# Moving the square root of the expert norms, and four logit blocks, around the last attention pair

### What is the reference?

```python
logits = x @ w_gate                      # layer 1, then assignment in sorted order, cap = N // E
h = np.maximum(x[mask] @ w1[e], 0.0); out[mask] = h @ w2[e]
...
xn = x / (np.linalg.norm(x, axis=-1, keepdims=True) + 1e-06)          # layer 2
en = expert_emb / (np.linalg.norm(expert_emb, axis=-1, keepdims=True) + 1e-06)
logits = xn @ en.T / tau
expert_idx = np.argmax(logits, axis=1)
```

### What was edited?

Four edits. On ACT the square root of the expert norms moves from the end of the last attention pair's step to behind the last two `normalise` calls. On DVE the squares move from ahead of `scales` of pair 14 to ahead of the copies of block 12. On DVE the copies of blocks 13 and 14 move ahead of `scales` of the last pair. On PE the logits of blocks 11 and 12 and the transposes of blocks 13 and 14 move ahead of `attend` of the last pair. In the diff G is 24, EARLY 11, B 4, PPB 4.

```diff
             # ACT, pair_step
                 nc.scalar.activation(sig[:, s, :, :], o_rows[:, s, :, :], ACT.Sigmoid).then_inc(sig_ready, 1)
-                if not more:
-                    act.wait_ge(sqrt_in, 1)
-                    nc.scalar.activation(emb_n[:, 1:2], emb_n[:, 0:1], ACT.Sqrt).then_inc(sqrt_ready, 1)
...
             act.sem_inc(ht_ready, 2)
+            act.wait_ge(sqrt_in, 1)
+            nc.scalar.activation(emb_n[:, 1:2], emb_n[:, 0:1], ACT.Sqrt).then_inc(sqrt_ready, 1)
...
             # DVE, logits_copies
                 routing_constants(g - 3)
+                if g == G // 2:
+                    emb_squares()
                 if g == G // 2 + 3:
                     emb_scale()
...
-            emb_squares()
             scales(B - 1, PPB - 2)
-            for g in range(EARLY, EARLY + 2):
+            for g in range(EARLY, EARLY + 4):
                 logits_copies(g)
             scales(B - 1, PPB - 1)
-            for g in range(EARLY + 2, G):
+            for g in range(EARLY + 4, G):
                 logits_copies(g)
...
             # PE
             logits_of(EARLY - 1, (EARLY - 1) % 2)
+            logits(EARLY)
+            turn1(EARLY + 2)
+            logits(EARLY + 1)
+            turn1(EARLY + 3)
             attend(B - 1, PPB - 1, 0, NC)
-            for g in range(EARLY + 2, G):
+            for g in range(EARLY + 4, G):
                 turn1(g)
                 logits(g - 2)
```

### Where does the old version spend its time?

The page is one execution under the profiler, slowest core; times in us unless marked ns, Lnnn a source line. Parts: engine busy times, 40 slices in busy tenths (PEclk is TensorE's granted clock), DMA queues, the critical chain, the costliest instruction groups (busy, mean ns, idle before and its releaser), DMA issues.

```text
span 818.0 us, 21186 instructions
## 1 busy us (share of the span) xinstructions
PE 749.2 (92%) x7388; PEld 651.5 (80%) x7395; DVE 438.0 (54%) x1239; ACT 303.1 (37%) x794; POOL 419.2 (51%) x574
## 2 busy tenths in 40 slices
PE   8999999977688888999999999799999999999993
PEld 3677888866567767999999998478888888989992
DVE  7898887367666665355666654822332322332321
ACT  3666666000000001476667776423333323333330
POOL 5677773174300002568887876433554665556540
PEclk9999999555555555999999999899999999999997
DMA  6666663959812226154564454265749758742220
GB/s 206 184 206 207 197 216 106 315 155 353 269 41 79 78 65 199 45 161 132 175 195 151 136 166 133 82 181 163 232 122 289 213 174 248 217 116 80 93 72 0
DMA packets 66179, 132.00 MB, mean 161 GB/s; under 512 B 14743, under 2 KB 48432, under 8 KB 64306
## 3 DMA queue, kind: packets, MB, share of 16 engines
q1 hardware_dynamic: 44770, 84.19, 33.4%
q0 software_dynamic: 9600, 35.85, 14.1%
q10 hardware_dynamic: 11728, 10.83, 4.8%
HBM read 93.58 MB, written 15.34 MB: 133 GB/s over the span
## 4 chain that ended last, share of the span: by engine, by line
PE 73%; DVE 12%; issue 5%; POOL 4%; ACT 3%; POOLq 0%; ACTq 0%; DVEq 0%; SPq 0%
PE bank L1603 10%; PE bank L1605 9%; PE bank L1604 9%; PE bank L1562 5%; PE bank L1538 3%; PE bank L1640 3%; PE bank L1440 3%; PE bank L1643 3%; PE bank L1644 3%; PE bank L1755 3%; PE bank L1367 3%; PE bank L1344 2%; PE bank L1410 2%; DVE routing_arena L1067 2%; PE bank L1737 2%
## 5 line engine op out<-in xcount | busy, mean ns | idle before, releaser
L1603 PE MATMUL bank<-w_hi,hT_hi 128*128 (+1 forms) x440 | 140.7, 320 | 5.3 <-DVE hT_lo L1182 2.9
L1604 PE MATMUL bank<-w_lo,hT_hi 128*128 (+1 forms) x440 | 136.7, 311 | 0.0
L1605 PE MATMUL bank<-w_hi,hT_lo 128*128 (+1 forms) x440 | 136.3, 310 | 0.0
L828 POOL TENSOR_TENSOR w_lo<-w_raw,w_hi 128x320 fp32r<-128x320 f32 x128 | 109.0, 879 | 21.6 <-ACT w_hi L555 16.8
L797 POOL TENSOR_TENSOR w_lo<-w_raw,w_hi 128x256 fp32r<-128x256 f32 x128 | 95.8, 779 | 36.1 <-DMA w_hi<-w_raw 32.9
L1603 PEld LDWEIGHTS bank<-w_hi,hT_hi 128*128 128x128 f32 x440 | 82.7, 188 | 8.2 <-issue 5.6
L770 POOL DMA_INDIRECT routing_arena<-x_rows,routing_arena x24 | 23.3, 970 | 123.0 <-DVE routing_arena L1170 103.8
L1604 PEld LDWEIGHTS bank<-w_lo,hT_hi 128*128 128x128 f32 x440 | 82.7, 188 | 0.0
L1605 PEld LDWEIGHTS bank<-w_hi,hT_lo 128*128 128x128 f32 x440 | 82.7, 188 | 0.0
L1257 DVE TENSOR_TENSOR xT_lo<-bank,xT_hi 128x256 fp32r<-128x256 f32 x31 | 13.2, 425 | 108.5 <-ACT xT_hi L632 108.5
L1182 DVE SCALAR_TENSOR_TENSOR hT_lo<-bank,hT_hi 128x384 fp32r<-128x384 f32 x64 | 35.6, 557 | 66.4 <-ACT hT_hi L570 66.4
(11 more groups left out here) (291 smaller groups left out, 1807.8 us busy)
## 6 DMA issues: line engine op xcount, KB each, us to landing
w_raw<-in_moe_w SPq DMA_DIRECT2D x16, 1280.0 KB, 7.0
w_raw<-in_moe_w SPq DMA_DIRECT2D x16, 1024.0 KB, 5.6
w_hi<-w_raw POOLq DMA_DIRECT2D x8, 1280.0 KB, 8.1
turn_arena<-in_moe_w2t SPq DMA_DIRECT2D x12, 768.0 KB, 5.4
w_raw<-in_moe_w SPq DMA_DIRECT2D x32, 256.0 KB, 6.5
w_hi<-w_raw POOLq DMA_DIRECT2D x8, 1024.0 KB, 7.9
routing_arena<-x_sorted ACTq DMA_DIRECT2D x31, 160.0 KB, 2.8
w_hi<-w_raw POOLq DMA_DIRECT2D x16, 256.0 KB, 8.9
```

Of the source, the lines that this page charges most:

```text
L828: last = nc.gpsimd.tensor_tensor(w2_part(w2_lo, n)[:, k, :], w2_raw[:, k, :], w2_part(w2_hi, n)[:, k, :], ALU.subtract)
L1603: T.matmul(dst, a_hi, b_hi, start=first, stop=False)
L1604: T.matmul(dst, a_hi, b_lo, start=False, stop=False)
L1605: return T.matmul(dst, a_lo, b_hi, start=False, stop=last)
```

### How fast was the old version?

| what | before |
|---|---|
| time, median of 3 runs | 820.2 us (820.02 to 825.45) |
| the profiled execution's own time | 820.2 us |
| its span | 818.0 us |
| PE busy | 749.2 us, 92% of the span |
| DVE busy | 438.0 us, 54% |
| ACT busy | 303.1 us, 37% |
| POOL busy | 419.2 us, 51% |
| PE's share of the chain that ended last | 73% |

### What was predicted before the run?

One chain of PE, ACT and DVE work sets the end. With the root ready near 143.3 us, block 15's logits begin near 145.3 instead of 140.5: 4.8 us lost, other moved work only reordered; forecast 824.6 us, range 819.5 to 828.5.

### What happened to the run time?

The edit cost 0.68% of the run time.

| what | before | after |
|---|---|---|
| time, median of 20 runs each | 820.46 us (814.23 to 828.45) | 825.65 us (821.53 to 832.19) |
| the profiled execution's span | 818.0 us | 823.8 us |
| PE busy | 749.2 us | 748.9 us |
| DVE, ACT, POOL busy | 438.0, 303.1, 419.2 us | 438.1, 303.3, 419.7 us |

The ratio after to before is 1.0068, 95% interval [1.0045, 1.0091]: slower by 0.7%, or 3.7 to 7.5 us of 820.46. No engine has more to do; the busy times agree within 0.5 us. What grew is waiting.

The account below looks back on a forecast made before the run.

Parts of the forecast that it names:

- The delay and its way to the end: Block 15's logits on PE begin near 145.3 instead of 140.5 us; the 4.8 us lost go through to the end.
- The gain that isn't used: ACT's table load (1.28 us) and root leave `normalise` of pair 14's way; unused, as DVE's block 11 copies waited until 132.03 anyway.
- The parts of the sum: `attend` near 136.3 to 138.7, scales until 139.5, normalise 2.32, table load 1.28, root 0.2: root ready near 143.3 us.
- The clock: Granted clock on PE, which fell in 139 to 140 us before, was expected to fall at about the same time.
- The way to the other side: Reordered PE work keeps full clock some 10 us longer, logit groups take 1.02 instead of 1.73 us; time becomes 817 us.
- The rival: In the experiments: late, partly half-clock attention of the last pair holds what follows, not the root; 825 to 826 us (1.0065).

### Why was the prediction right?

**The main cause.** The change made the kernel 0.7% slower (820.46 to 825.65 us, ratio 1.0068) because it put the square root of the expert norms behind the last pair's `normalise` on ACT, while DVE's expert scaling, which needs the root, stayed ahead of the copies of block 15, which PE needs. PE then sat idle for 3.69 us ahead of block 15's logits, which started 5.5 us later, counted from block 10's; the rest of the 5.5, about 1.6 us, is an `attend` that ran at half clock in the profiled execution. With only the expert scaling moved two blocks down, and the root as late as ever, the kernel took 821.28 us, 0.9999 [0.9975, 1.0023] of the time before, an interval wholly below the changed kernel's [1.0045, 1.0091].

**The delay and its way to the end: right.** The prediction went through the new order of ACT and DVE and found block 15's logits 4.8 us later (measured 5.5 in the profile), and it said that PE was busy without a break from there on, so that the delay goes through. From these logits to DVE's copy behind the last logits it took 18.6 us before and after, so up to there it did. The medians differ by 5.2 us. The forecast of 824.6 us, in a range of 819.5 to 828.5, compares with 825.65. It lies 0.4 below 820.2 plus 4.8, for which the prediction gives no reason.

**The gain that isn't used: right.** The prediction held that a faster `normalise` of pair 14 would bring nothing. Without the root ahead of it, it did start earlier, 1.5 us behind the start of block 10's logits (131.67 and 130.15) instead of 3.0 (133.94 and 130.91), but `scales` of the last pair now waited for the late `attend` instead, and ACT idled for 5.42 us.

**The parts of the sum.** Two terms were off. The squares were taken at 1.12 us and a reduction; at their new place, with POOL idle, they took 0.47 and 0.47, and `attend` began 4.7 us behind the start of block 10's logits instead of the 5.4 that was forecast (1.0 before). `attend` itself was taken at some 2.4 us, about what it needed at full clock (2.3); in the profiled execution it took 3.9 us (134.81 to 138.69), nearly all of it at a granted clock of 0.50. The two errors go against each other. The root was ready at 143.2, as forecast (143.3), but this execution reached block 10's logits 0.76 us earlier than the one before; counted from them it was 13.1 us instead of 12.4, and it would have been about 11.5 at full clock, an estimate from the two durations of `attend`. The delay of block 15's logits would then have been near 4.0 us. That the forecast came so close is in part luck.

**The clock: wrong, at a small price.** The prediction expected one fall near 139.7 us as before. The profile after has a fall at about 134.7, a return at about 138.2 and a second fall at about 145. The first one costs some 1.0 to 1.6 us: `attend` took 1.6 longer, and with the root between the two `normalise` calls the stage (from the start of block 10's logits to DVE's copy behind the last ones; 28.3 us before, 33.8 after) had the same dip and took 28.9 us, where with only the expert scaling moved it had none and took 27.8. The way to the other side that the prediction named, the full clock held some 10 us longer, did come in part (5 us longer), but 3.5 us at half clock had come off it ahead of that, and PE was idle for 3.7 of the 5 us. The logits of blocks 15 and 16 still came at the lower clock, in 1.73 and 1.57 us; with the expert scaling moved they took 0.92 and 1.16.

**The rival: out as the main cause.** The rival was that the last pair's attention, which the change puts later, holds what follows, wherever the root stands. Late attention alone, with root and squares at their old places, took 822.24 us (1.002 [0.9992, 1.0048]) and a stage of 27.6 us against 28.3 before. The root's move alone took 821.52 us (1.0024 [0.9995, 1.0052]) and 1.4 us more in the stage. In the profiles the whole change cost 5.5, more than the sum of these parts (1.4 and -0.6) even without the 1.0 to 1.6 us of the clock's dip. The reading is that the root now follows an attention that itself starts 3.6 us later (4.7 us behind block 10's logits instead of 1.0), where each delay alone was partly hidden by the other path. The times agree with this without proving it: the medians of the parts lie 0.8 and 1.6 us above the 820.68 timed beside them, which add up to 2.4 of 5.2, and both intervals hold 1. Nor are the two parts the whole change: the move of the squares was not run alone.

**What stays open.** Behind the stage not every microsecond was followed. In absolute time DVE's copy at its end is 4.8 us later than before, ACT's operation at the end of the routing 3.5 us later (309.5 and 313.0), so 1.3 us had come back by then, and the end of the span is 5.8 us later; PE's clock returned to full speed at about 326 instead of 324 us. From that ACT operation to the end of the span the six profiled kernels took 508.5 to 513.9 us, with the same work, so single executions differ there by as much as the whole effect, and what the change costs in all is read from the medians. How often the half clock comes during `attend`, and whether the new order makes it more frequent, was not measured. The mean granted clock over an execution was 0.876 in the middle of the changed kernel's executions and 0.878 both before and with the expert scaling moved; which part of the 5.2 us goes by way of the clock was not separated.

### What carries over to other kernels?

Before a small operation is moved to a "free" place on one engine, follow who reads it: a wait in another engine's program order holds all that stands behind it there, not only the reader. Two delays that each hide mostly in the slack of the other (1.4 us and nothing in the profiles here) can cost far more together (5.5 us, of which 1.0 to 1.6 were the clock). Moving the reader down two blocks, one number in the program, gave it back (821.28 us), with the operation left where it was.

### What did the runs show of the hardware?

- The same product of squares, 8x320 with both inputs in on-chip memory, took 1.12 us on DVE beside POOL's product for the tokens (128.93 to 130.14 before) and 0.47 us with POOL idle. A cast of 128x128 went the other way: 0.23 us before, 1.11 us after, when it started at 134.33, 0.21 us behind such a POOL operation of 1.23 us. The Trainium skill, page "SBUF — State Buffer", section "SBUF: two separate sides", says that DVE and GpSimd share a pair of ports as an exclusive lock, which a DVE operation takes in a two-port mode, or with two inputs in SBUF against a GpSimd operation that reads SBUF. The four durations agree with that, for the cast if it ran in such a mode, which the trace does not show; no run here took the neighbour away alone.
- The switch to the root cost a table load of 1.28 us in all six kernels profiled. The Trainium skill, page "ScalarE: Activation LUTs", section "What ACT_TABLE_LOAD costs", gives about 1283 ns for the load, with which the trace agrees, and about 1380 ns of drain for each switch, of which this trace shows nothing: `normalise` ended at 141.72, the load began at 141.74, and the root began at 143.03. The measurement decides here.
- The granted clock fell from 1.00 to 0.50 during `attend` in two of the four profiled executions that have it in the new order, though PE shows as busy all through it (2.00 of 2.00 us in 136 to 138), and was back at 1.00 by 138.5 us, while PE had gone on with the same kind of work. Two of these four kernels, one with the fall and one without, give all engines the same instructions up to there.
